# The second 512 tokens as two MoE tiles of 256, low parts of w_out and of the first 16 elu steps on DVE, and a new program order in units 0 to 5

**Profiler page.** One profiled execution on the slowest core, in us unless ns is written; L12 is line 12 of the kernel. 1 busy time (PEld: TensorE's weight loads), 2 busy tenths in 40 slices (PEclk: granted clock), 3 DMA queues, 4 the chain that ended last, 5 costly groups with the idle time before them and its releaser, 6 DMA issues.

```text
span 887.5 us, 17942 instructions
## 1 busy us (share of the span) xinstructions
PE 825.2 (93%) x7436; PEld 694.1 (78%) x7436; DVE 433.5 (49%) x653; ACT 495.5 (56%) x743; POOL 329.4 (37%) x266
## 2 busy tenths in 40 slices
PE   0864979999999999999999999999999999999998
PEld 0753969878887888788878888888888888888886
DVE  6779886947575756666666322333121121212120
ACT  8998867686868686868686445632121211212111
POOL 3265733534343444444444324546132221304021
PEclk9985999999999999999999999999999999999999
DMA  9235464454536362627171551030010102000000
GB/s 347 84 128 125 109 218 112 146 162 129 163 92 182 109 193 63 209 83 215 40 233 39 164 204 63 1 118 8 23 49 3 70 0 72 1 36 1 31 6 36
DMA packets 68305, 90.25 MB, mean 102 GB/s; under 512 B 15360, under 2 KB 49664, under 8 KB 67712
## 3 DMA queue, kind: packets, MB, share of 16 engines
q1 hardware_dynamic: 68224, 89.10, 32.3%
HBM read 62.28 MB, written 26.81 MB: 100 GB/s over the span
## 4 chain that ended last, share of the span: by engine, by line
PE 78%; ACT 10%; issue 4%; DVE 4%; DMA 3%; POOL 1%; SPq 0%; ACTq 0%; DVEq 0%; POOLq 0%
PE bank L1388 76%; ACT t L798 3%; ACT ge L798 2%; DMA ai<-in_a_im 1%; DMA qt<-q_cols 1%; ACT L807 1%; ACT L809 1%; PE bank L1428 1%; ACT sn L798 1%; DVE t L1069 1%; DVE qp L1072 1%; ACT gh L798 1%; DVE ge L1069 1%; DVE sc L1221 1%; POOL kd L686 0%
## 5 line engine op out<-in xcount | busy, mean ns | idle before, releaser
L689 POOL TENSOR_TENSOR gl<-ge,gh 128x512 fp32r<-128x512 f32 x96 | 133.7, 1395 | 229.2 <-ACT gh L798 229.2
L1072 DVE TENSOR_TENSOR hm<-bank,hm 128x512 f32<-128x512 f32 x72 | 49.8, 692 | 224.0 <-PE bank L1388 218.2
L1388 PE MATMUL bank<-xh,wih 128*128 128x512 f32 (+1 forms) x336 | 124.7, 371 | 15.2 <-DVE wil L1072 13.8
L1388 PE MATMUL bank<-gh,woh 128*128 128x512 f32 (+1 forms) x336 | 126.2, 375 | 2.4 <-ACT x2s L798 2.2
L1388 PE MATMUL bank<-xh,wah 128*128 128x512 f32 x324 | 126.0, 389 | 0.0
L1388 PE MATMUL bank<-xl,wah 128*128 128x512 f32 x324 | 126.0, 389 | 0.0
L1388 PE MATMUL bank<-xh,wal 128*128 128x512 f32 x324 | 126.0, 389 | 0.0
L1388 PE MATMUL bank<-gl,woh 128*128 128x512 f32 (+1 forms) x336 | 122.2, 364 | 0.0
L689 POOL TENSOR_TENSOR hl<-hm,hh 128x512 fp32r<-128x512 f32 x36 | 46.5, 1293 | 203.6 <-ACT hh L798 203.6
L1388 PE MATMUL bank<-xl,wih 128*128 128x512 f32 (+1 forms) x336 | 121.9, 363 | 0.0
L1388 PE MATMUL bank<-xh,wil 128*128 128x512 f32 (+1 forms) x336 | 121.9, 363 | 0.0
(11 more groups left out here) (108 smaller groups left out, 1478.2 us busy)
## 6 DMA issues: line engine op xcount, KB each, us to landing
q_cols<-qp SPq DMA_DIRECT2D x22, 384.0 KB, 2.8
k_cols<-kp SPq DMA_DIRECT2D x22, 384.0 KB, 3.5
qt<-q_cols SPq DMA_DIRECT2D x22, 384.0 KB, 4.3
kt<-k_cols SPq DMA_DIRECT2D x22, 384.0 KB, 4.1
vt<-in_v_turned SPq DMA_DIRECT2D x12, 448.0 KB, 5.0
kd<-in_k SPq DMA_DIRECT2D x12, 384.0 KB, 6.7
vv<-in_v SPq DMA_DIRECT2D x12, 384.0 KB, 5.8
qd<-in_q SPq DMA_DIRECT2D x12, 384.0 KB, 5.9
```

The lines of the kernel that those rows point to most:

```text
L689: return nc.gpsimd.tensor_tensor(dst, whole, high.bitcast(f32), ALU.subtract)
L1072: return nc.vector.tensor_tensor(dst, a, b, op)
L1388: return nc.tensor.matmul(dst, lhsT, rhs, start=start, stop=stop)
```

**Timings so far.**

- time, median of 3 runs: 889.73 us (888.82 to 890.3)
- the profiled execution, its time and its span: 889.18 us, 887.5 us
- PE busy: 825.2 us, 93% of the span, 7436 matmuls
- PE weight loads: 694.1 us, 78%
- ACT busy: 495.5 us, 56%
- DVE busy: 433.5 us, 49%
- POOL busy: 329.4 us, 37%
- mean granted PE clock: 0.978 of 2.4 GHz
- PE in the chain that ended last: 78% of the span

**Reference program.**

```python
mag = np.sqrt(a_re * a_re + a_im * a_im)
scale = np.minimum(mag, 0.999) / (mag + 1e-06)
for t in range(S):                       # S = 768; 4 batches, 8 heads, D = 48
    S_re, S_im = a_re_n * S_re - a_im_n * S_im + k[t] v[t]^T, a_re_n * S_im + a_im_n * S_re
    y[t] = q[t] @ S_re
x = y as (3072 tokens, 384)
h = x @ w_in                             # 384 -> 2048
g = np.where(h > 0, h, np.exp(np.minimum(h, 0)) - 1)
x = g @ w_out                            # 2048 -> 384
h = np.maximum(np.maximum(x @ w1, x @ w2), x @ w3)   # 384 -> 768
out = h @ w_out2                         # 768 -> 384
```

**Modification.** Chunk 1 is done as chunk 0 is, as two tiles of 256 tokens in which a step takes two blocks of hidden columns; the number of steps stays 96. The low parts of w_out (four pieces) and of elu steps 0 to 15 are subtracted on DVE and no longer on POOL. The tables of positions of units 0 to 3 are new, and units 4 and 5 get tables of their own. The new tables of units 0, 2, 4 and 5, and lines of those of units 1 and 3, are left out here.

```diff
     NG = NT * C1
     HALF = T // 2
     CH = C1 // 2
-    TILES = NT + 1
+    HALVED = 2
+    TILES = NT + HALVED
 
...
     AT_SECOND = {
-        "square": -26, "square_im": 8, "squared": -13, "root": -1, "denominator": 0, "inverse": 22, "log_decay": 48,
-        "signed": 57, "tangent": 33, "arctan": 56, "angle": 60, "scan_lam": 51, "center": 54, "exps": 67, "ends": 72,
...
-        "rotate_q_b": 77, "rotate_k_b": 80, "state_decay": 64, "s_a": 101, "s_b": 135, "kr_a": 123, "kr_b": 146,
...
-        "y_a": 129, "y_b": 151, "inc_a": 140, "inc_b": 180, "state_add_a": 129, "state_add_b": 164, "x_high_a": 112,
...
+        "square": -32, "square_im": -6, "squared": -44, "root": -9, "denominator": -14, "inverse": -4, "log_decay": -7,
+        "signed": -4, "tangent": -4, "arctan": -1, "angle": -1, "scan_lam": -5, "center": -3, "exps": 3, "ends": 0,
...
+        "rotate_q_b": 78, "rotate_k_b": 84, "state_decay": 64, "s_a": 90, "s_b": 129, "kr_a": 112, "kr_b": 160,
...
+        "y_a": 123, "y_b": 164, "inc_a": 157, "inc_b": 168, "state_add_a": 140, "state_add_b": 174, "x_high_a": 112,
...
...
     AT_FOURTH = {
-        "square": -107, "square_im": -144, "squared": -107, "root": -99, "denominator": -99, "inverse": -65,
...
-        "state_decayed_b": 59, "y_a": 64, "y_b": 89, "inc_a": 83, "inc_b": 136, "state_add_a": 73, "state_add_b": 161,
...
+        "square": -84, "square_im": -254, "squared": -87, "root": -80, "denominator": -79, "inverse": -76, "log_decay": -49,
...
+        "state_decayed_b": 59, "y_a": 160, "y_b": 202, "inc_a": 188, "inc_b": 205, "state_add_a": 188, "state_add_b": 232,
...
     }
 
-    WHEN = {what: {STEPS * u + (AT_FIRST if u == 0 else AT_SECOND if u == 1 else AT_THIRD if u == 2 else AT_FOURTH if u == 3 else AT)[what]: u + (what in AT_FIRST_B and u > 0)
...
+    }
+
+    OWN = (AT_FIRST, AT_SECOND, AT_THIRD, AT_FOURTH, AT_FIFTH, AT_SIXTH)
+    WHEN = {what: {STEPS * u + (OWN[u] if u < len(OWN) else AT)[what]: u + (what in AT_FIRST_B and u > 0)
                    for u in range(NU)} for what in AT}
     for what in AT_FIRST_B:
         WHEN[what][AT_FIRST_B[what]] = 1
     SPLIT = {
-        "w_in_high": (108, 123, 197, 215), "w_out_high": (119, 124, 207, 216), "w_in_low": (116, 126, 196, 214),
-        "w_out_low": (137, 138, 206, 217), "w_load": (117, 121, 123, 133),
+        "w_in_high": (103, 108, 150, 229), "w_out_high": (109, 116, 195, 233), "w_in_low": (106, 108, 173, 223),
+        "w_out_low": (137, 138, 206, 217), "w_load": (118, 119, 122, 127),
+    }
+    SPLIT_DVE = {
+        "w_out_low": (111, 112, 218, 231),
     }
     TO_TURN = {
         "q_rows": (114, 120), "k_rows": (115, 121), "q_back": (116, 122), "k_back": (117, 123),
     }
     TO_COPY_DVE = {
-        "q_back": (121,), "k_back": (122,),
+        "q_back": (113,), "k_back": (117,),
     }
     TO_COPY = {
-        "q_rows": (111, 117), "k_rows": (112, 118), "q_back": (113, 120), "k_back": (114, 121),
+        "q_rows": (110, 117), "k_rows": (111, 118), "q_back": (113, 121), "k_back": (114, 122),
     }
-    FIRST_POS = min([min(w) for w in WHEN.values()] + [min(w) for w in SPLIT.values()])
+    FIRST_POS = min([min(w) for w in WHEN.values()] + [min(w) for w in SPLIT.values()] +
+                    [min(w) for w in SPLIT_DVE.values()])
     X_DONE = AT["tile"]
     EARLY = 2 * STEPS + X_DONE
     START = STEPS
     LAST_POS = (NU - 1) * STEPS + X_DONE
     WZ = 4
     GR = 3
+    W_BY_DVE = 4
+    G_BY_DVE = 16
     QD = 32
     CONSTANTS = 4 + 4 + 2 * HB - 1 + 2
     TRIG = "trig_and_small"
@@ -391,17 +424,20 @@
 
         def tile_of(g):
 
-            if g < C1:
+            if g < HALVED * C1:
                 t, j = divmod(g, CH)
-                return t, j, slice(t * HALF, (t + 1) * HALF)
+                return t, j, slice(t % 2 * HALF, (t % 2 + 1) * HALF)
             t, j = divmod(g, C1)
-            return t + 1, j, slice(0, T)
+            return t + HALVED, j, slice(0, T)
 
         def begins(t):
-            return CH * t if t < 2 else C1 * (t - 1)
+            return CH * t if t < 2 * HALVED else C1 * (t - HALVED)
 
         def chunk_of_tile(t):
-            return max(t - 1, 0)
+            return t // 2 if t < 2 * HALVED else t - HALVED
+
+        def last_tile(i):
+            return 2 * i + 1 if i < HALVED else i + HALVED
 
         def keeps(n):
             return n < (NU - UPC) * PAIR
@@ -576,8 +612,8 @@
                                  end_cols[u].rearrange("e j (d x) -> (j d) e x", d=DD)).then_inc(l_end, 16)
 
             def store_x2(i):
-                sp.wait_ge(x2a, 2 * (i + 2))
-                sp.wait_ge(x2v, i + 2)
+                sp.wait_ge(x2a, 2 * (last_tile(i) + 1))
+                sp.wait_ge(x2v, last_tile(i) + 1)
                 sp.dma_start(x2_rows[i], x2s[:, i % 2, :, :]).then_inc(s_x2, 16)
 
             def load_weights(z):
@@ -717,13 +753,21 @@
                 tt(halves[:, z, b, :, 0], halves[:, z, b, :, 0], halves[:, 1 - z, b, :, 1], ALU.mult).then_inc(dtot, 1)
 
             def low_g(g):
+                if g < G_BY_DVE:
+                    return
                 pool.wait_ge(ghi, g + 1)
+                if g == G_BY_DVE and g >= 1:
+                    pool.wait_ge(glo, g)
                 if g >= GR:
                     pool.wait_ge(down, g - GR + 1)
                 low(gl[:, g % GR, :], ge[:, g % 2, :], gh[:, g % GR, :]).then_inc(glo, 1)
 
             def w_out_low(z):
+                if z < W_BY_DVE:
+                    return
                 pool.wait_ge(wohi, z + 1)
+                if z == W_BY_DVE:
+                    pool.wait_ge(wolo, z)
                 cols = slice(4 * z, 4 * z + 4)
                 low(wol[:, cols, :], wor[:, cols, :], woh[:, cols, :]).then_inc(wolo, 1)
 
@@ -1271,6 +1315,19 @@
                 dve.wait_ge(whi, z + 1)
                 tt(wil[:, z, :, :], wir[:, z, :, :], wih[:, z, :, :].bitcast(f32), ALU.subtract).then_inc(wlo, 1)
 
+            def w_out_low(z):
+                dve.wait_ge(wohi, z + 1)
+                cols = slice(4 * z, 4 * z + 4)
+                tt(wol[:, cols, :], wor[:, cols, :], woh[:, cols, :].bitcast(f32), ALU.subtract).then_inc(wolo, 1)
+
+            def low_g(g):
+                if g >= G_BY_DVE:
+                    return
+                dve.wait_ge(ghi, g + 1)
+                if g >= GR:
+                    dve.wait_ge(down, g - GR + 1)
+                tt(gl[:, g % GR, :], ge[:, g % 2, :], gh[:, g % GR, :].bitcast(f32), ALU.subtract).then_inc(glo, 1)
+
             def w123_low(n):
                 dve.wait_ge(wahi, n + 1)
                 tt(wal[:, n // KC, n % KC, :], war[:, n // KC, n % KC, :], wah[:, n // KC, n % KC, :].bitcast(f32),
@@ -1348,6 +1405,8 @@
                     reduced(at(x, "reduced"))
                 if x in SPLIT["w_in_low"]:
                     w_in_low(SPLIT["w_in_low"].index(x))
+                if x in SPLIT_DVE["w_out_low"]:
+                    w_out_low(SPLIT_DVE["w_out_low"].index(x))
 
             for x in range(FIRST_POS, START):
                 attention(x)
@@ -1359,6 +1418,7 @@
                     elu_g(g)
                     for x in after(2 * g):
                         attention(x)
+                    low_g(g)
                     for x in after(2 * g + 1):
                         attention(x)
                 s = g - (NG - C1)
@@ -1493,14 +1553,14 @@
                 i = chunk_of_tile(t)
                 r = i % 2
                 if g == begins(t):
-                    emptied(pe, "y", B * i + B - 1 if t >= 2 else PAIR * t + 1)
+                    emptied(pe, "y", B * i + B - 1 if t >= 2 * HALVED else PAIR * t + 1)
                 if g >= 2:
                     pe.wait_ge(elu, g - 1)
                 if t == 0 and j % 2 == 0:
                     pe.wait_ge(wlo, j // 2 + 1)
-                for z in range(2 if t < 2 else 1):
-                    c = 2 * j + z if t < 2 else j
-                    dst = bank[g % 2][:, z * HALF:(z + 1) * HALF] if t < 2 else bank[g % 2][:, :]
+                for z in range(2 if t < 2 * HALVED else 1):
+                    c = 2 * j + z if t < 2 * HALVED else j
+                    dst = bank[g % 2][:, z * HALF:(z + 1) * HALF] if t < 2 * HALVED else bank[g % 2][:, :]
                     cols = slice(c % 4 * P, (c % 4 + 1) * P)
                     for kk in range(KC):
                         last = three(dst, wih[:, c // 4, kk, cols], wil[:, c // 4, kk, cols],
@@ -1514,9 +1574,9 @@
                     pe.wait_ge(wolo, j // 2 + 1)
                 if g == begins(t) and t >= 1:
                     pe.wait_ge(x2a, 2 * t - 1)
-                for z in range(2 if t < 2 else 1):
-                    c = 2 * j + z if t < 2 else j
-                    src = slice(z * HALF, (z + 1) * HALF) if t < 2 else tok
+                for z in range(2 if t < 2 * HALVED else 1):
+                    c = 2 * j + z if t < 2 * HALVED else j
+                    src = slice(z * HALF, (z + 1) * HALF) if t < 2 * HALVED else tok
```

(93 more changed lines are left out.)

**Estimate beforehand.** The prediction took TensorE (PE) to bound the kernel once it has work, with gains before 200 us. From 889.7 us it took 20 idle and 3 half-speed, added 5 for the later first step and 4 for halving: 876 us, range 862 to 890.

**Outcome.** Change in run time: -0.91%.

| | before | after |
|---|---|---|
| time, median | 889.28 us (888.41 to 890.3, 4 runs) | 880.72 us (878.82 to 883.2, 4 runs) |
| ratio, 95% interval | | 0.9909 (0.9886 to 0.9932) |
| profiled execution: time, span | 889.18, 887.5 us | 883.2, 881.5 us |
| PE busy, matmuls | 825.2 us, 7436 | 828.8 us, 7724 |
| span less PE busy | 62.3 us | 52.7 us |

The kernel is 8.6 us faster. The profiled execution after is the slowest of the four; in it PE idles 9.6 us less and is busy 3.6 us more, which makes the 6.0 us between the spans.

The account below looks back on a forecast made before the run.

Parts of the forecast that it names:

- PE bounds the kernel once it has work, and the gain lies before 200 us: From 400 us on PE is busy 483.7 of 488 us; before 200 us it starves during chunk 0's 16 steps.
- About 20 of the 34 us of PE's idle time from 40 to 200 us go: Windows from 40 to 200 us leave PE idle about 34 us, 13.8 us in one w_in wait; about 20 us should go.
- the reason given first: Chunk 1's second half waits for unit 3 until step 24, so unit 3's work spreads to where DVE and ACT have room.
- 3 us of half-speed matmuls go: From 60 to 90 us PE does 10 us of work at clock 0.54 to 0.61; about 3 us should go.
- The first step comes 5 us later: Unit 1's gates stand ahead of the first MoE step, which may start some 5 us later; a cost.
- The halving costs 4 us: 288 matmuls of 512 columns become 576 of 256, at 0.12 us each against 0.227 us: 4 us cost.
- The low parts on DVE eat part of the gain, as DVE is already full: DVE takes about 20 us of work where it is at 8 to 10 tenths; the loss is within the 20 us gain.
- The strongest rival: Unit 1's gates, with DVE fullest, delay the first step 15 us and only move the starvation: about 894 us; slower had 0.18.
- The sum: Whole kernel: 889.7 - 20 - 3 + 5 + 4, about 876 us; faster by over 0.2% had chance 0.76.

**Why the time fell, and where the prediction was right or wrong.**

The main cause: two parts of the change pay only together. They are the new order of units 0 to 2 with the weight pieces, and the move of the low parts from POOL to DVE. With chunk 1 halved and unit 3 late (its work put off into the steps of chunk 1) in all four kernels, the times were:

| | low parts on POOL | low parts on DVE |
|---|---|---|
| old order of units 0 to 2 | 897.5 us | 902.8 us |
| new order of units 0 to 2 | 898.7 us | 880.7 us |

Alone, the order costs 1 us (within the scatter) and the move costs 5 us (7 us if each time is taken against the kernel before that ran beside it); together they take off 17 us. Against the kernel before, the halving alone cost about 3 us and the halving with units 3 to 5 in their new order 8 us, so the whole change is 9 us faster.

What the order does is seen in the start of step 4, the fifth of the 96 steps of the first MoE layer (its elu on DVE). With the low parts on DVE it comes at 101.4 us in the old order and at 76.9 in the new one, since the third piece of w_in no longer keeps PE waiting for 10.3 us and most of unit 1's gates are done ahead of the first step. That puts more work on DVE before the first step, and so the order pays only if DVE is not held up there. With the low parts on POOL it is: a DVE product of 0.56 us took 3.77 us beside a POOL subtraction of 3.43 us. Summed over the DVE operations that began from 20 to 60 us, the time above the usual one of their kind (the lowest tenth of the same operation in the eight traces, where it was exceeded by over 10%) was 7.5 us with the low parts on POOL and 0.5 us in the changed kernel; from 20 to 240 us it was 37.9 and 18.1 us. DVE took on 21.0 us of subtractions (12.6 us for the elu steps, 8.4 for w_out) and, by these sums, was freed of 19.8 us of standing still. Its busy time over the whole span even fell, from 446.9 to 441.2 us.

In the old order DVE was freed too, of 14.7 us from 20 to 240 us (33.0 to 18.3), but of 1.0 us only up to 60 us, and its busy time rose by no more than 1.8 us (441.6 to 443.4). So the amount of work does not explain why the move costs there. The place does in part: the first two w_out pieces then stand on DVE between the first steps, ahead of the first elu low part, for which PE waits 4.8 us. That this is all of the 5 to 7 us is not shown.

What the hold-up alone is worth was tested for the w_out pieces. With only these four back on POOL, two of DVE's products again took 3.6 and 3.8 us, PE waited for none of the four pieces, and the kernel took 891.7 us, 11 us more than the changed kernel (7 us in the profiled executions). Moving the sixteen elu low parts back as well cost another 7 us (9 us). There POOL's own program is a rival to the hold-up, and no run separates the two: PE waited 4.2 us for the first of them, which stood behind four gate products on POOL (2.2 us in the changed kernel, where DVE makes it).

The Trainium skill, "SBUF — State Buffer", section "SBUF: two separate sides", says that DVE and GpSimd share a pair of ports as an exclusive lock for the whole of an instruction, and that DVE operations with two SBUF inputs are among those that need it. The trace agrees, with its 3.77 us for 0.56.

The prediction, point by point:

- *PE bounds the kernel once it has work, and the gain lies before 200 us.* Right. The 16 steps of chunk 0 end 24 us earlier, though 17.7 us of that is given back by step 32.
- *About 20 of the 34 us of PE's idle time from 40 to 200 us go.* The windows give 34.5 us before and 19.0 after, so 15.5 us. The size was near, but no run bears out the reason given first, that unit 3 moves out of the steps of chunk 0: with the old order of units 0 to 2, the late units made the kernel 5 us slower than the halving alone, and under the new order they were not taken back. It was named in a second place that w_in's third piece stands earlier, and that belongs to the part which carries the gain. So the near size is in part luck.
- *3 us of half-speed matmuls go.* They don't. Busy time times the missing share of the clock, from 20 to 240 us, is 8.5 us before and 8.7 after. By windows of 10 us the clock was below full from 30 to 40, 60 to 100 and 120 to 140 us before, and is so from 40 to 90 us after. A new window at a clock of 0.66, from 250 to 260 us, adds 2.8 us. It goes with a new wait of PE of 2.7 us, from 249.1 to 251.8 us, for a mask on DVE. The Trainium skill, "TensorE: Matmul & The Clock Gate", section "What's actually happening", has the clock throttled when TensorE idles and released by activity; the trace agrees in that the clock falls with the 2.7 us wait, after 50 us at full clock in which PE was busy 48.3 us.
- *The first step comes 5 us later.* It came 8 us later, at 56.7 us; PE's idle time before 40 us grew by 2.3 us, and the rest of the delay lies in the windows behind.
- *The halving costs 4 us.* Alone it cost about 3 us, and PE's busy time is up by 3.6 us.
- *The low parts on DVE eat part of the gain, as DVE is already full.* This is the step that failed. With the old order the kernel did get slower (by 7 us with that move alone), and with the new one the sign was wrong: taking the move back costs 18 us. The prediction counted operations as work on one engine or the other. It missed that POOL's work stops DVE, so that the move costs DVE about nothing in either order, and that the place of the low parts in a program decides what PE waits for.
- *The strongest rival: the gates of unit 1 put the first step back by 15 us, for about 894 us.* Not with the low parts on DVE, where the first step came 8 us later. With them on POOL in the same order it came at 61.8 us, 13 us later than before, and the time was 898.7 us.
- *Left out:* PE idles 3.7 us more after 200 us, the new wait of 2.7 us among it.

The sum came to 876 us and the time to 880.7, within the stated range. In the profiled executions the span fell by 6 us where the sum had 14. The 8 us between are 4.5 us less idle time removed from 40 to 200 us, 3.7 us of new idle time behind it, and busy time up by 3.6 us instead of 1, less 2.7 us, as idle time before 40 us grew by 2.3 us and not 5. The profiled execution is 2.5 us above the median of the four.

Of the 17.7 us given back between steps 16 and 32, 14.6 us are more work of PE (attention that had to be done at some time, and the halving) and 3.1 us are idle. Open is what the late unit 3 and the halving are worth under the new order; no run takes them back there.

**What to carry to other kernels.**

Before an elementwise operation is put on GpSimd to spare VectorE, look in the timeline for a VectorE operation with two SBUF inputs that is several times as long as its kind: the spared engine may be standing still for it. Parts of a schedule change can each make the kernel slower and together make it faster, so neither judge a part by its run alone nor credit the gain to the part with the most obvious reason. A lead gained in the middle of a saturated stretch is not time saved; compare the same milestone behind the stretch to which the work was moved.

**What the runs showed of the hardware that was not expected.**

The hold-up is seen in both directions and lasts nearly to the other's end: DVE's 0.56 us product lasted 3.77 us behind POOL's 3.43 us subtraction, and a square on POOL of 1.47 us (its median in the kernel before, from 20 to 200 us) lasted 3.04 us where a DVE subtraction of 1.75 us with two SBUF inputs had begun 0.03 us ahead of it, by this timeline of the changed kernel with the low parts on POOL. The profile counts the standing still as busy time, and its spans on POOL are rough.

```profile
32.17 1.75 DVE L1116 TENSOR_TENSOR wil<-wir,wih 128x1536 fp32r<-128x1536 f32 x1
32.20 3.04 POOL L722 TENSOR_TENSOR t<-ai 128x768 f32<-128x768 f32 x1 [0.56 <-DVE t L1116]
```

In the kernel before, matmuls of 256 columns at full clock follow each other every 0.120 us (near 45 us) and those of 512 every 0.227 us (near 600 us; both medians), so halving the columns costs 6% per column.
